# Weight operands laid out with all high parts ahead of all low parts, and their eight places reordered

## The edit

In SBUF a weight tile had its places outermost and the two parts within: place, part, 128 columns. Now it has part, place, 128 columns. In DRAM the kept tensors had, for each of the four block names, (plain or sum) x (high and low, 256 columns); now they have high and low outermost, each with eight places of 128 columns, of which the plain blocks hold 2 to 5 and the sums 0, 1, 6 and 7. The order of the blocks in the inputs is reversed, and the places of the seven products follow; the two loads take places 4 to 7 and 0 to 2 in place of 0 to 3 and 5 to 7. A store of sums is now two transfers; the counts on its semaphores follow.

```diff
-W_AT = (0, 1, 3, 6, 5, 2, 7)
-BLOCK_AT = {"11": 0, "22": 1, "12": 2, "21": 3}
+W_AT = (5, 7, 6, 2, 1, 4, 0)
+BLOCK_AT = {"21": 0, "12": 1, "22": 2, "11": 3}
+FIRST, REST = slice(4, 8), slice(0, 3)
+BLOCKS_AT, SUMS_AT = slice(2 * P, 6 * P), (slice(0, 2 * P), slice(6 * P, 8 * P))
...
-        wu = sb("wu", [P, UP_RING, 2, 8, 2, P], fp32r)
+        wu = sb("wu", [P, UP_RING, 2, 2, 8, P], fp32r)
# ow_raw, ow, wd_raw, wd, prep_raw and prep in the same way
...
-        wu_kept = nc.dram_tensor("wu_kept", (LAYERS, FC, P, 2, 4, 2, 2 * P), fp32, kind="Internal").ap()
-        wd_kept = nc.dram_tensor("wd_kept", (LAYERS, FC, P, 4, 2, 2 * P), fp32, kind="Internal").ap()
+        wu_kept = nc.dram_tensor("wu_kept", (LAYERS, FC, P, 2, 2, 8 * P), fp32, kind="Internal").ap()
+        wd_kept = nc.dram_tensor("wd_kept", (LAYERS, FC, P, 2, 8 * P), fp32, kind="Internal").ap()
...
-                    to, of = ow_raw[:, slot, :, :, 1, :], wu_in[0, f, :, :, :]
-                    sp.dma_start(to, of.rearrange("p c (r n) -> p c r n", r=4)).then_inc(ow_loaded[slot], 16)
+                    sp.dma_start(ow_raw[:, slot, :, 1, :, :].rearrange("p c r n -> p c (r n)"), wu_in[0, f, :, :, :])\
+                      .then_inc(ow_loaded[slot], 16)
...
-                for rows, loaded in ((slice(0, 4), wu_loaded), (slice(5, 8), wu_second_loaded)):
-                    sp.dma_start(wu[:, slot, :, rows, :, :].bitcast(fp32).rearrange("p c r z n -> p c (r z n)"),
-                                 wu_kept[q // PAIRS, f, :, :, :, :, :].rearrange("p c b s n -> p c (b s) n")[:, :, rows, :]
-                                 .rearrange("p c r n -> p c (r n)")).then_inc(loaded[slot], 16)
+                for rows, loaded in ((FIRST, wu_loaded), (REST, wu_second_loaded)):
+                    sp.dma_start(wu[:, slot, :, :, rows, :].bitcast(fp32).rearrange("p c z r n -> p (c z) (r n)"),
+                                 wu_kept[q // PAIRS, f, :, :, :, rows.start * P:rows.stop * P].rearrange("p c z n -> p (c z) n"))\
+                      .then_inc(loaded[slot], 16)
...
-                sp.dma_start(prep_buf(k)[2], of.rearrange("p (r n) -> p r n", r=4)).then_inc(prep_loaded[b], 16)
+                sp.dma_start(prep_buf(k)[2].rearrange("p r n -> p (r n)"), of).then_inc(prep_loaded[b], 16)
...
-                sp.dma_start(to, prep[:, b, :, :, :].bitcast(fp32).rearrange("p r z n -> p r (z n)")).then_inc(prep_stored[b], 16)
+                of = prep[:, b, :, :, :].bitcast(fp32).rearrange("p z r n -> p z (r n)")
+                if sums:
+                    for half in range(2):
+                        sp.dma_start(to[:, :, SUMS_AT[half]], of[:, :, 2 * P * half:2 * P * (half + 1)]).then_inc(prep_stored[b], 16)
+                else:
+                    sp.dma_start(to[:, :, BLOCKS_AT], of).then_inc(prep_stored[b], 16)
...
-                        mm = pe.matmul(up_ps[BANK_OF[i]][:, :], wu[:, slot, c, W_AT[i], wp, :], (x_hi, x_lo)[xp][:, i, c, :],
+                        mm = pe.matmul(up_ps[BANK_OF[i]][:, :], wu[:, slot, c, wp, W_AT[i], :], (x_hi, x_lo)[xp][:, i, c, :],
...
-                act.activation(wd[:, slot, :, 0, :], wd_raw[:, slot, :, 1, :], ACT.Copy).then_inc(wd_hi, 1)
+                act.activation(wd[:, slot, 0, :, :], wd_raw[:, slot, 1, :, :], ACT.Copy).then_inc(wd_hi, 1)
```

More of the change, by code:

```diff
@@ L73 @@
 PREP_LOAD, PREP_SUM, PREP_HI, PREP_LO, PREP_STORE = (2, 2), (None, 8), (5, 10), (6, 11), (7, 12)
+PREP_STORED = [16 * sum(1 + p[4] for p in PREP[k % PREP_RING:k + 1:PREP_RING]) for k in range(len(PREP))]
 PREP_SUMS = [4 * sum(p[4] for p in PREP[:k + 1]) for k in range(len(PREP))]
@@ L132, in build @@
         xraw = sb("xraw", [P, 2, KC, TILE])
-        with nc.sbuf_tensor("ow_raw", [P, ODD_RING, 2, 4, 2, P], fp32) as ow_raw:
+        with nc.sbuf_tensor("ow_raw", [P, ODD_RING, 2, 2, 4, P], fp32) as ow_raw:
             pass
-        with nc.sbuf_tensor("ow", [P, ODD_RING, 2, 4, 2, P], fp32r) as ow:
+        with nc.sbuf_tensor("ow", [P, ODD_RING, 2, 2, 4, P], fp32r) as ow:
             pass
-        wu = sb("wu", [P, UP_RING, 2, 8, 2, P], fp32r)
-        with nc.sbuf_tensor("wd_raw", [P, DOWN_RING, 8, 2, P], fp32) as wd_raw:
+        wu = sb("wu", [P, UP_RING, 2, 2, 8, P], fp32r)
+        with nc.sbuf_tensor("wd_raw", [P, DOWN_RING, 2, 8, P], fp32) as wd_raw:
             pass
-        wd = sb("wd", [P, DOWN_RING, 8, 2, P], fp32r)
+        wd = sb("wd", [P, DOWN_RING, 2, 8, P], fp32r)
         with nc.sbuf_tensor("early_sets", [P, 3, 2048], fp32) as early_sets:
@@ L155, in build @@
         acc = sb("acc", [P, 2, KC, TILE])
-        with nc.sbuf_tensor("prep_raw", [P, PREP_RING, 4, 2, P], fp32) as prep_raw:
+        with nc.sbuf_tensor("prep_raw", [P, PREP_RING, 2, 4, P], fp32) as prep_raw:
             pass
@@ L159, in build @@
             pass
-        prep = sb("prep", [P, PREP_RING, 4, 2, P], fp32r)
+        prep = sb("prep", [P, PREP_RING, 2, 4, P], fp32r)
         odd_h = (first_h, last_h)
@@ L300, in prep_buf @@
             b = k % PREP_RING
-            return prep[:, b, :, 0, :], prep[:, b, :, 1, :], prep_raw[:, b, :, 1, :]
+            return prep[:, b, 0, :, :], prep[:, b, 1, :, :], prep_raw[:, b, 1, :, :]
         def preps(n, i, stage):
@@ L343, in kept @@
                     if piece[:3] == (layer, kind, f):
-                        sp.wait_ge(prep_stored[k % PREP_RING], 16 * (k // PREP_RING + 1))
+                        sp.wait_ge(prep_stored[k % PREP_RING], PREP_STORED[k])
             def load_odd_up(layer, f):
@@ L354, in load_odd_up @@
                 if layer:
-                    to, of = ow[:, slot, :, :, :, :].bitcast(fp32), wu_kept[1, f, :, :, :, 0, :]
-                    sp.dma_start(to.rearrange("p c r z n -> p c r (z n)"), of).then_inc(ow_loaded[slot], 16)
-                else:
-                    to, of = ow_raw[:, slot, :, :, 1, :], wu_in[0, f, :, :, :]
-                    sp.dma_start(to, of.rearrange("p c (r n) -> p c r n", r=4)).then_inc(ow_loaded[slot], 16)
+                    to, of = ow[:, slot, :, :, :, :].bitcast(fp32), wu_kept[1, f, :, :, :, BLOCKS_AT]
+                    sp.dma_start(to.rearrange("p c z r n -> p (c z) (r n)"), of.rearrange("p c z n -> p (c z) n"))\
+                      .then_inc(ow_loaded[slot], 16)
+                else:
+                    sp.dma_start(ow_raw[:, slot, :, 1, :, :].rearrange("p c r n -> p c (r n)"), wu_in[0, f, :, :, :])\
+                      .then_inc(ow_loaded[slot], 16)
             def store_odd_up(f):
@@ L364, in store_odd_up @@
                 sp.wait_ge(wu_lo_pool, f + 1)
-                sp.dma_start(wu_kept[0, f, :, :, :, 0, :], ow[:, slot, :, :, :, :].bitcast(fp32).rearrange("p c r z n -> p c r (z n)"))\
-                  .then_inc(ow_stored[slot], 16)
+                sp.dma_start(wu_kept[0, f, :, :, :, BLOCKS_AT].rearrange("p c z n -> p (c z) n"),
+                             ow[:, slot, :, :, :, :].bitcast(fp32).rearrange("p c z r n -> p (c z) (r n)")).then_inc(ow_stored[slot], 16)
             def load_up(n):
@@ L402, in load_down @@
                             sp.wait_ge(wd_stored[step // 2 % DOWN_RING], 32 * (step // 2 // DOWN_RING + 1))
[L403 to L406, removed]
+                    for rows in (FIRST, REST):
+                        sp.dma_start(wd[:, slot, :, rows, :].bitcast(fp32).rearrange("p z r n -> p z (r n)"),
+                                     wd_kept[q // PAIRS, step, :, :, rows.start * P:rows.stop * P]).then_inc(wd_loaded[slot], 16)
                 else:
@@ L410, in load_down @@
                         if v < DOWN_PAIRS:
-                            sp.dma_start(wd_raw[:, slot, rows, 1, :], wd_in[0, 2 * v + dp, :, :].rearrange("p (r n) -> p r n", r=4))\
+                            sp.dma_start(wd_raw[:, slot, 1, rows, :].rearrange("p r n -> p (r n)"), wd_in[0, 2 * v + dp, :, :])\
                               .then_inc(wd_loaded[slot], 16)
                         else:
-                            sp.dma_start(wd[:, slot, rows, :, :].bitcast(fp32).rearrange("p r z n -> p r (z n)"),
-                                         wd_kept[1, 2 * (v - DOWN_LAST) + dp, :, :, 0, :]).then_inc(wd_loaded[slot], 16)
+                            sp.dma_start(wd[:, slot, :, rows, :].bitcast(fp32).rearrange("p z r n -> p z (r n)"),
+                                         wd_kept[1, 2 * (v - DOWN_LAST) + dp, :, :, BLOCKS_AT]).then_inc(wd_loaded[slot], 16)
             def store_down(v):
@@ L421, in store_down @@
                 for dp in range(2):
-                    sp.dma_start(wd_kept[0, 2 * v + dp, :, :, 0, :],
-                                 wd[:, slot, 4 * dp:4 * dp + 4, :, :].bitcast(fp32).rearrange("p r z n -> p r (z n)"))\
+                    sp.dma_start(wd_kept[0, 2 * v + dp, :, :, BLOCKS_AT],
+                                 wd[:, slot, :, 4 * dp:4 * dp + 4, :].bitcast(fp32).rearrange("p z r n -> p z (r n)"))\
                       .then_inc(wd_stored[slot], 16)
@@ L429, in load_prep @@
                 if k >= PREP_RING:
```

(35 more changed lines are left out.)

## The program it belongs to

```python
scores = scale * np.matmul(q_c, k_c.transpose(0, 1, 2, 4, 3))      # chunks of 64
attn = softmax(scores); out = np.matmul(attn, v_c)
x = out.transpose(0, 2, 1, 3).reshape(4608, 512)
# layer, twice; the second on x / rms(x) * rms_g
g = x @ w_gate                # 512 x 1536
silu = g * (1.0 / (1.0 + np.exp(-g)))
x = (silu * (x @ w_val)) @ w_out          # 1536 x 512
```

## The kernel as it stood

| | before |
|---|---|
| time, median of 3 runs | 1809.15 us (1806.88 to 1809.23) |
| the profiled execution's own time | 1813.12 us |
| its span | 1811.3 us |
| PE busy | 1720.5 us (95%) |
| VectorE / ScalarE / GpSimd busy | 1211.5 / 879.3 / 966.4 us |
| DMA packets | 273242, of them 179296 under 2 KB |
| moved | 464.03 MB, mean 256 GB/s |
| chain of waits, shares | PE 69%, DVE 10%, DMA 6%, issue 5%, POOL 4%, SPq 3%, ACT 2% |

### One profiled run, no edit

How to read it: one execution, slowest core, us unless ns; L and a number is a source line. 1 busy time by engine, 2 the same in 40 slices (tenths; PEclk the granted TensorE clock), 3 DMA queues, 4 the chain that set the end, 5 groups by cost and what they waited for, 6 DMA issues and landing times.

```text
span 1811.3 us, 24259 instructions
## 1 busy us (share of the span) xinstructions
PE 1720.5 (95%) x8227; PEld 1388.2 (77%) x8227; DVE 1211.5 (67%) x1604; ACT 879.3 (49%) x1399; POOL 966.4 (53%) x826
## 2 busy tenths in 40 slices
PE   7797999999998999989998999999999999999999
PEld 6676787878886787767776787888878787888787
DVE  5445677777768667767768676868686867665611
ACT  5564566547655566544345344534354345434311
POOL 3447655765458544676748653755285538533200
PEclk9898999999999999999999999999999999999999
DMA  9999899699977998689787855575557555755662
GB/s 310 354 324 293 312 325 305 221 325 349 306 261 237 379 323 297 216 282 337 247 285 229 308 190 185 189 276 183 183 183 276 185 191 201 249 194 196 219 229 95
DMA packets 273242, 464.03 MB, mean 256 GB/s; under 512 B 13408, under 2 KB 179296, under 8 KB 271968
## 3 DMA queue, kind: packets, MB, share of 16 engines
q1 hardware_dynamic: 273120, 462.48, 75.4%
HBM read 368.05 MB, written 94.37 MB: 255 GB/s over the span
## 4 chain that ended last, share of the span: by engine, by line
PE 69%; DVE 10%; DMA 6%; issue 5%; POOL 4%; SPq 3%; ACT 2%; DVEq 0%; ACTq 0%; POOLq 0%
PE up_b L649 18%; PE up_e L649 11%; PE up_a L649 11%; PE dn_b L680 9%; PE dn_e L680 6%; PE dn_a L680 5%; DMA prep_raw<-wu_in 3%; DVE h_lo L876 2%; PE up_a L690 2%; PE up_e L690 2%; DMA prep_raw<-wd_in 2%; DVE acc L892 2%; PE att L585 2%; PE att L604 1%; DVE h_odd L853 1%
## 5 line engine op out<-in xcount | busy, mean ns | idle before, releaser
L649 PE MATMUL up_b<-x_hi,wu 128*128 128x512 f32 x1152 | 412.1, 398 | 38.0 <-DVE h_even L842 14.1
L649 PEld LDWEIGHTS up_b<-x_hi,wu 128*128 128x128 f32 x1152 | 218.1, 189 | 98.3 <-DVE h_even L842 21.5
L649 PE MATMUL up_a<-x_hi,wu 128*128 128x512 f32 x768 | 270.4, 393 | 2.6 <-DMA wu<-wu_kept 2.6
L649 PE MATMUL up_e<-x_hi,wu 128*128 128x512 f32 x768 | 271.0, 393 | 1.5 <-POOL x_lo L1340 1.5
L892 DVE TENSOR_TENSOR acc<-dn_b,acc 128x512 f32<-128x512 f32 x256 | 175.2, 684 | 128.9 <-PE dn_b L680 128.5
L649 PE MATMUL up_b<-x_lo,wu 128*128 128x512 f32 x576 | 226.8, 394 | 0.0
L680 PE MATMUL dn_b<-h_hi,wd 128*128 128x512 f32 x576 | 226.7, 394 | 0.1
L892 DVE TENSOR_TENSOR acc<-dn_e,acc 128x512 f32<-128x512 f32 x176 | 120.5, 685 | 133.0 <-PE dn_e L680 132.6
L1364 POOL TENSOR_TENSOR h_lo<-h_even,h_hi 128x512 fp32r<-128x512 f32 x48 | 67.9, 1415 | 259.1 <-ACT h_hi L1137 259.1
L1345 POOL TENSOR_TENSOR h_even<-gate,h_even 128x512 f32<-128x512 f32 x96 | 136.2, 1430 | 79.4 <-DVE h_even L847 68.3
L649 PEld LDWEIGHTS up_a<-x_hi,wu 128*128 128x128 f32 x768 | 146.1, 190 | 33.9 <-DMA wu<-wu_kept 3.1
(11 more groups left out here) (192 smaller groups left out, 3699.8 us busy)
## 6 DMA issues: line engine op xcount, KB each, us to landing
wu<-wu_kept SPq DMA_DIRECT2D x96, 1024.0 KB, 6.4
wu<-wu_kept SPq DMA_DIRECT2D x96, 768.0 KB, 8.1
wd<-wd_kept SPq DMA_DIRECT2D x108, 512.0 KB, 5.3
wu_kept<-prep SPq DMA_DIRECT2D x72, 512.0 KB, 5.1
wd<-wd_kept SPq DMA_DIRECT2D x96, 384.0 KB, 6.7
prep_raw<-wu_in SPq DMA_DIRECT2D x72, 256.0 KB, 7.6
wd_kept<-prep SPq DMA_DIRECT2D x36, 512.0 KB, 4.5
kp<-k_in SPq DMA_DIRECT2D x30, 512.0 KB, 5.9
```

The lines of the kernel that those rows point to most:

```text
L649: mm = pe.matmul(up_ps[BANK_OF[i]][:, :], wu[:, slot, c, W_AT[i], wp, :], (x_hi, x_lo)[xp][:, i, c, :], start=OPENS[i] and c == 0 and z == ...
```

## Measured

Change in run time: -0.36%.

| | before | after |
|---|---|---|
| time, median | 1808.63 us (6 runs) | 1801.1 us (1799.51 to 1807.0, 6 runs) |
| ratio after / before | | 0.9964, 95% interval 0.9947 to 0.998 |
| the profiled execution's own time | 1813.12 us | 1807.0 us |
| its span | 1811.3 us | 1805.2 us |
| DMA packets, those under 2 KB | 273242, 179296 | 265179, 125152 |

The kernel became faster by 0.36%. Timed again, the ratio was 0.9978 (0.9968 to 0.9988), so the two timings put the gain at 6.5 and 4 us. The last two rows of the table place it in this pair of profiles: the phase before the first block is 5.3 us shorter, and the rest, 1,636 us, took 0.9 us less.

The account below looks back on a forecast made before the run. The prediction took PE, busy for 95% of the span, to bound the kernel, with gains only from its idle time in the first 190 us. Sum: 1809 - 6 + 1 = 1804 us, range 1796 to 1811.

Parts of the forecast that it names:

- The steady stretches give nothing and lose nothing: Where PE runs without a break (400 to 1,800 us): same matmuls, block-load packets halve to 2 and 1.5 KB, should cost little.
- The first phase: some 11 us of transfer time saved: First 190 us, DMA full at 20.1 GB/s per engine, 6% less than later: 6% of 190 us is 11 us.
- PE takes half of it, 6 us: First 190 us: PE can gain only what it idles, so half of the 11 us is booked, 6 us.
- What shrinks is PE's idle time for softmax steps, or its one wait of 6.0 us for a weight split: PE's idle time open to the gain: 20.5 us before 120 us, mostly softmax steps, and one 6.0 us weight-split wait.
- SyncE's stretched issues lie on the chain: First 190 us: raw-load issues stretch from 0.545 us to a median of 1.0, maximum 3.6 us, and lie on the chain.
- Stores cut in two cost up to 1 us: Stores of sums: 72 more issues of about 0.4 us, nearly all off the chain, cost under 1 us.
- The strongest way to a slower time: Up to 1,000 us: fixed packet cost makes block loads late, some tile-pair turns wait 2 us more: 1815 us; slower 0.14.

## Afterwards

### Why the prediction was right

The main cause of the measured gain is the size of the pieces in which raw weights land in the first 170 us, ahead of the first block (the first matmul that reads kept weights from `wu`): 2 KB for 512 B. With all raw loads alone put back to 512 B the kernel took 1807.9 us, ratio 0.9999 to the kernel before, where the change had 0.9964 and, timed again, 0.9978. With only those of the second layer put back, which come later, the gain stayed (0.9974). PE's idle time ahead of the first block tells the same: 29.2 us before, 25.5 and 25.1 in two profiles after, 29.6 with the raw loads put back.

- *The steady stretches give nothing and lose nothing.* Right, as far as the times resolve it. From the first block to the end it was 1637.2 us before and 1636.4 after. The halved packets of the block loads cost the engines 8 ns for each packet more, but PE waited for such a load once, 2.2 us for 2.6 before. With 512 B pieces put back only in the second layer's preparations the queue had 20 us more work between 175 and 1,000 us, and no loss was seen (0.9974 beside 0.9978).
- *The first phase: some 11 us of transfer time saved.* The mechanism was right and the size low. For the same bytes ahead of the first block the packets took 172.8 us per engine before and 157.2 after, 15.6 us less. The estimate took the rate of the later stretches, 6% higher, as what larger pieces would reach; those stretches have small packets too, and the engines went past them, from 20.1 to 22.2 GB/s each. Counted by packets, 28,707 fewer at 8 ns over 16 engines are 14.4 us.
- *PE takes half of it, 6 us.* The mechanism was right and the share high. PE's idle time fell by 3.7 to 4.1 us, about a quarter of the 15.6; the interval of the second timing (0.9968 to 0.9988) gives 2 to 6 us, the first 4 to 10. That 1804 us came close is in part luck: too little saved and too large a share of it made up for each other.
- *What shrinks is PE's idle time for softmax steps, or its one wait of 6.0 us for a weight split.* It was the first: the waits of the attention steps for two copies on ScalarE fell from 13.0 to 9.4 us, while the wait for the split was 5.7 us after. The way there was not in the prediction. GpSimd waited 36.1 us for the loads of the preparations in place of 44.7, and ScalarE's splits, which stand ahead of those copies, waited 33.6 us for GpSimd in place of 38.3. With the raw loads put back the waits of the attention steps and those of GpSimd rose again, to 12.2 and 42.0 us.
- *SyncE's stretched issues lie on the chain.* They shortened (median 1,006 to 644 ns), but whether that bought any of the time stays open.
- *Stores cut in two cost up to 1 us.* Not tested by itself. Twelve more issues of another kind, in the same phase, showed no cost (0.9976 beside 0.9978). With raw loads and stores put back, the 72 issues, twelve others and the halved block loads together cost 0 to 3 us (1.0009, 1.0 to 1.0017), so 1 us fits.
- *The strongest way to a slower time, a fixed cost of a packet that the stretch up to 1,000 us can't hide.* The fixed cost exists, 8 ns, and that stretch hid it: 20 us more of packet time moved nothing that could be seen.

The plain stores' 2 KB pieces give less, if anything. Put back alone for the up weights, they left the time as it was (0.9972); put back together with the raw loads they took it from 0.9999 (0.9989 to 1.0008) to 1.0009 (1.0 to 1.0017), and these intervals overlap.

### What to carry to other kernels

Look for the phase in which the DMA's busy share is at 1, and count packets there, not over the kernel: the change removed 3% of all packets and 47% of those ahead of the first block, and the gain came from there. Where a layout must serve a load, a split and a later read, give the long runs to the transfers of the full phase and let the transfers of the relaxed phase have the shorter ones. A gain in a queue reaches PE through whatever stands behind it in program order; here that was copies on ScalarE with nothing to do with weights. One wait of PE in one profile can mislead: the wait for `xraw` was 8.7 us both with the gain and with the raw loads put back, and only its sum with the wait for `kp` told them apart.

### What the runs showed of the hardware that was not expected

- The median time of a packet is a straight line from 512 B to 4 KB: 27, 46, 65, 84, 121 and 159 ns. Four pieces of 512 B cost 108 ns, one of 2 KB 84 ns. The means lie higher under load, up to 192 ns for 4 KB (before, 175 to 1,000 us).
- With the same bytes queued, SyncE's issues took longer where the pieces were more. The first nine issues took the same time in both kernels; behind the `ow_raw` load of 512 KB among them the next two issues took 3.48 us where it had 1,024 pieces, and 1.38 us (1.32 in the second profile) where it had 256. The queue's timeline, before and after:

```profile
4.49 0.65 SPq L359 DMA_DIRECT2D ow_raw<-wu_in  x1
5.18 3.48 SPq L455 DMA_DIRECT2D qv<-v_in  x2
```

```profile
4.50 0.64 SPq L363 DMA_DIRECT2D ow_raw<-wu_in  x1
5.18 1.38 SPq L464 DMA_DIRECT2D qv<-v_in  x2
```

- Two profiles of the same kernel differed by 4.0 us in PE's busy time of the first phase (143.3 and 139.3 us), at granted clocks of 0.93 and 0.96. The idle time was steadier, 25.5 and 25.1 us; over the five profiles with 2 KB pieces it spread over 1.2 us, the start of the first block over 4.4.
